# Turning each block by square transposes and DMAs, and another order in the head

### Which function is being tuned?

```python
w = np.exp(weight_gen - max over taps); w = w / (sum over taps + 1e-09)
x = einsum('bshk,bskhg->bshg', w, x_unf)            # 7 taps, 8 heads of 24
h = x @ moe_w_in;  x = (h - tanh(h)) @ moe_w_out
h = x @ moe2_w_in
g = (a0 + a1*h + a2*h**2 + a3*h**3) / (1 + abs(b0)*abs(h) + abs(b1)*h**2 + 1e-6)
out = g @ moe2_w_out
```

### What does the change do?

From block 1 on, TensorE turns nothing. VectorE transposes each token's 128 x 192 values in squares of 32 x 32 into `mixed_t`, and 32 DMAs a block carry the squares to their partitions, in `in_lo` and (twice) in `mid_rest`, from which ScalarE and VectorE split them. Within each group of 128 columns the tokens stand in another order than before, so block 0, still turned by TensorE, is written in that order too, and four DMAs store a block's result instead of one. The splits of the next input move from chunk 0 of the second half to chunks 4 (ScalarE) and 5 (VectorE).

In the head, the block's own rows are loaded before the rows of its neighbours and without the wait on the cleared rows. VectorE mixes the whole of block 0, from the last tap to the first. The first layer's up weights come in three pieces of columns, whose low parts GpSimd makes except for one. TensorE does 24 transposes of the identity before the turn of block 0 and 12 after it. The splits of the down weights move into the first chunks, and GpSimd takes two more mixing steps of block 2.

```diff
 def mix_step_of(...):
+    kk = LOOK - k if first_block else k       # used in place of k for taps and rows
...
 def load(blk):                                # blocks 0 and 1
-    sp.wait_ge(cleared, blk + 1)
+    if blk == 1:
+        sp.wait_ge(cleared, 2)
     sp.dma_start(x_rows[:, halo:, :]..., x_runs[:, 0:own * D])
+    if blk == 0:
+        sp.wait_ge(cleared, 1)
...
 # SyncE, body(n)
-    sp.dma_start(out_runs[:, bass.ds((n - 2) * (TPB * D), TPB * D)], res[:, :]).then_inc(stored, 16)
+    for t in range(TPB):
+        sp.dma_start(out_runs[:, bass.ds(((n - 2) * TPB + t) * D, D)].rearrange("(a i) d -> i a d", i=SQ),
+                     res[t * SQ:(t + 1) * SQ, :].rearrange("i (a d) -> i a d", d=D)).then_inc(stored, 16)
...
+if known(n, 0, NB - 1):
+    sp.wait_ge(turned, n + 2)
+    sp.wait_ge(hid1_ready, (n + 1) * NC)
+    for a_ in range(P // SQ):
+        cols, rows = slice(a_ * P, (a_ + 1) * P), slice(a_ * SQ, (a_ + 1) * SQ)
+        for b_ in range(D // SQ):
+            squares = mixed_t[rows, b_ * P:(b_ + 1) * P]
+            if b_ < P // SQ:
+                sp.dma_start(in_lo[0][b_ * SQ:(b_ + 1) * SQ, cols].bitcast(F32), squares).then_inc(in1_landed, 16)
+            else:
+                for first in (0, D1):
+                    row = first + b_ * SQ - P
+                    sp.dma_start(mid_rest[row:row + SQ, cols], squares).then_inc(in1_landed, 16)
...
 # ScalarE
 def input_high(blk):
-    act.wait_ge(turned, blk + 1)
-    nc.scalar.copy(in_hi[0][:, :], hid[:, 2, :]).then_inc(split1_hi, 1)
-    nc.scalar.copy(in_tail[0][0:D1, :], hid[0:D1, 3, :]).then_inc(split1_hi, 1)
+    act.wait_ge(in1_landed, blk * LANDED)
+    nc.scalar.copy(in_hi[0][:, :], in_lo[0][:, :].bitcast(F32)).then_inc(split1_hi, 1)
+    nc.scalar.copy(in_tail[0][:, :], mid_rest[:, :]).then_inc(split1_hi, 1)
...
-if half == 1 and cc == 0 and has1(n + 1):
+if half == 1 and cc == 4 and has1(n + 1):
     input_high(n + 1)
...
 # TensorE
+pe.wait_ge(mix_done, MIX_STEPS - 5)
+warm(24)
 pe.wait_ge(mixed_ready, 1)
-pe.wait_ge(share_ready, 1)
-turn(mixed)
+turn_0()
+warm(12)
...
-if half == 1 and cc == 0 and has1(n + 1):
-    pe.wait_ge(g1_ready, n * NC + HALF + 7)
-    pe.wait_ge(mixed_ready, n + 2)
-    turn(mixed)
...
 # VectorE
+def squares(blk, t):
+    if t == 0:
+        dve.wait_ge(mixed_ready, blk + 1)
+        wait(dve, in1_landed, (blk - 1) * LANDED)
+    turning = nc.vector.transpose(mixed_t[:, :].rearrange("p (b t i) -> p t b i", t=TPB, i=SQ)[:, t, :, :],
+                                  mix_sum[:, t * D:(t + 1) * D].rearrange("p (b i) -> p b i", i=SQ))
+    if t == TPB - 1:
+        turning.then_inc(turned, 1)
...
-mix(nc.vector, 0, tokens=slice(0, MIX_SHARE))
-weight_tail_low(nc.vector, 0, raw_up, cols=FIRST_COLS)
-weight_low(nc.vector, 0, raw_up, cols=FIRST_COLS)
-input_low(0)
-weight_tail_low(nc.vector, 0, raw_up, cols=REST_COLS, done=up_rest_ready, pieces=2)
-taps_centre(1)
+mix(nc.vector, 0)
+input_low_0()
+weight_tail_low(nc.vector, 0, raw_up, cols=SECOND_COLS, done=up_second_ready, pieces=2)
...
+if half == 1 and known(n, 0, NB - 1):
+    if isinstance(n, int) and n == 0:
+        pieces = {5: (0, 1), 6: (2, 3)}.get(cc, ())
+    else:
+        pieces = (cc - 1,) if 1 <= cc <= TPB else ()
+    for t in pieces:
+        squares(n + 1, t)
```

More of the change, by code:

```diff
@@ L13 @@
 LOOK = 6
+SQ = 32
 TPB = 4
@@ L16 @@
 LAG2 = 3
-MIX_SHARE = 3
 MIX_FIRST = 6
@@ L38, in taps_mlp_mlp_kernel @@
     ROWS = TPB + LOOK
+    LANDED = 16 * (P // SQ) * (D + D1) // SQ
     MIX_STEPS = 2 * K - 1
@@ L80, in taps_mlp_mlp_kernel @@
         mix_sum = sb("mix_sum", [P, TPB * D])
-        mixed = sb("mixed", [P, TPB * D])
+        mixed_t = sb("mixed_t", [P, TPB * D])
         res = sb("res", [P, TPB * D])
@@ L103, in taps_mlp_mlp_kernel @@
         up_ready = [sem("up_ready1"), sem("up_ready2")]
-        up_rest_ready = sem("up_rest_ready")
+        up_second_ready, up_rest_ready = sem("up_second_ready"), sem("up_rest_ready")
         down1_hi_ready, down1_ready = sem("down1_hi_ready"), sem("down1_ready")
@@ L107, in taps_mlp_mlp_kernel @@
             sem, ("tap_step", "tap_exp", "tap_norm", "taps_ready", "mix_done", "mixed_ready"))
-        share_done, share_ready = sem("share_done"), sem("share_ready")
-        turned, split1_hi, in1_ready = map(sem, ("turned", "split1_hi", "in1_ready"))
+        turned, in1_landed, split1_hi, in1_ready = map(
+            sem, ("turned", "in1_landed", "split1_hi", "in1_ready"))
         split2_hi, mid_split, in2_ready = map(sem, ("split2_hi", "mid_split", "in2_ready"))
@@ L122, in block_loads @@
         def block_loads(blk):
-            return 48 * (blk + 1) if isinstance(blk, int) and blk < 2 else blk * 16 + 80
+            return 48 * blk + 32 if isinstance(blk, int) and blk < 2 else blk * 16 + 64
         def iterations(eng, body):
@@ L171, in mix_step_of @@
                 eng.wait_ge(step, base + j)
-                wait(eng, turned, blk)
-                eng.tensor_tensor(mixed[:, own], total, product, ALU.add).then_inc(finished, 1)
+                eng.tensor_tensor(total, total, product, ALU.add).then_inc(finished, 1)
                 return
@@ L178, in mix_step_of @@
                 return
+            first_block = isinstance(blk, int) and blk == 0
             if j == 0:
                 eng.wait_ge(taps_ready, blk + 1)
-                eng.wait_ge(block_in, block_loads(blk))
-                wait(eng, finished, blk)
+                if first_block:
+                    eng.wait_ge(own0_in, 16)
+                else:
+                    eng.wait_ge(block_in, block_loads(blk))
+                wait(eng, turned, blk)
+            if first_block and j == 1:
+                eng.wait_ge(block_in, block_loads(0))
             if k >= 3:
@@ L185, in mix_step_of @@
             n_heads = (tokens.stop - tokens.start) * H
-            tap = taps[:, tokens.start * H:tokens.stop * H, k:k + 1].to_broadcast([P, n_heads, G])
-            rows = x_rows[:, tokens.start + k:tokens.stop + k, :].rearrange("p t (h g) -> p (t h) g", g=G)
+            kk = LOOK - k if first_block else k
+            tap = taps[:, tokens.start * H:tokens.stop * H, kk:kk + 1].to_broadcast([P, n_heads, G])
+            rows = x_rows[:, tokens.start + kk:tokens.stop + kk, :].rearrange("p t (h g) -> p (t h) g", g=G)
             dst = total if j == 0 else product
@@ L193, in mix @@
                 mix_step_of(eng, blk, j, **share)
-        FIRST_COLS, REST_COLS = slice(0, F // 4), slice(F // 4, F)
+        FIRST_COLS, SECOND_COLS, REST_COLS = slice(0, F // 4), slice(F // 4, F // 2), slice(F // 2, F)
         def weight_low(eng, i, raw, cols=slice(0, F), done=None, pieces=0):
@@ L205, in weight_tail_low, with by_token @@
                               ALU.subtract).then_inc(done or up_ready[i], 1)
+        def by_token(tile):
+            return tile.rearrange("p (a t i) -> p t a i", t=TPB, i=SQ)
         block = ctx.enter_context(nc.Block())
@@ L229, in _ @@
             load(0)
-            sp.dma_start(raw_up[:, 0, :], w_in1[0:P, :]).then_inc(raw1_in, 16)
-            for half in range(2):
-                sp.dma_start(raw_up[half * D1:(half + 1) * D1, 1, :], w_in1[P:D, :]).then_inc(raw1_in, 16)
+            for cols, landed in ((FIRST_COLS, raw1_in), (SECOND_COLS, raw1_second_in), (REST_COLS, raw1_rest_in)):
+                for half in range(2):
+                    sp.dma_start(raw_up[half * D1:(half + 1) * D1, 1, cols], w_in1[P:D, cols]).then_inc(landed, 16)
+                sp.dma_start(raw_up[:, 0, cols], w_in1[0:P, cols]).then_inc(landed, 16)
             sp.dma_start(raw_down, w_out1_v).then_inc(raw_down_in, 16)
             sp.wait_ge(mixed_ready, 1)
-            sp.wait_ge(share_ready, 1)
             load(1)
@@ L238, in _ @@
             sp.wait_ge(up_ready[0], 2)
+            sp.wait_ge(up_second_ready, 2)
             sp.wait_ge(up_rest_ready, 2)
@@ L250, in body @@
                     load(n + 2)
+                if known(n, 0, NB - 1):
[6 more added lines that the diff above has]
+                            if b_ < P // SQ:
+                                sp.dma_start(in_lo[0][b_ * SQ:(b_ + 1) * SQ, cols].bitcast(F32),
+                                             squares).then_inc(in1_landed, 16)
+                            else:
+                                for first in (0, D1):
+                                    row = first + b_ * SQ - P
+                                    sp.dma_start(mid_rest[row:row + SQ, cols], squares).then_inc(in1_landed, 16)
             iterations(sp, body)
-            sp.wait_ge(stored, 16 * NB)
+            sp.wait_ge(stored, 16 * TPB * NB)
         @block.gpsimd
@@ L261, in _ @@
                                     base=0, pattern=[[-1, P]], channel_multiplier=1).then_inc(ident_ready, 1)
-            mix(nc.gpsimd, 0, tokens=slice(MIX_SHARE, TPB), step=share_done, finished=share_ready)
+            weight_tail_low(nc.gpsimd, 0, raw_up, cols=FIRST_COLS)
```

(103 more changed lines are left out.)

6 lines of the change are left out of this document (3 added, 3 removed).

### Where does the old version spend its time?

How to read it: one execution, slowest core, us unless ns; L and a number is a source line. 1 busy time by engine, 2 the same in 40 slices (tenths; PEclk the granted TensorE clock), 3 DMA queues, 4 the chain that set the end, 5 groups by cost and what they waited for, 6 DMA issues and landing times.

```text
span 1313.0 us, 20487 instructions
## 1 busy us (share of the span) xinstructions
PE 1259.5 (96%) x6016; PEld 1069.2 (81%) x6016; DVE 1157.2 (88%) x1770; ACT 1199.4 (91%) x1940; POOL 977.1 (74%) x712
## 2 busy tenths in 40 slices
PE   1989999999999999999999999999999999999987
PEld 1668888888888888888888888888888888888765
DVE  6989988889998888988888998888989888898798
ACT  2479999999999999999999999999999999999987
POOL 5688797877879777788877878887787978744533
PEclk9999999999999999999999999999999999999989
DMA  8311000000100101010010101001010010000000
GB/s 191 100 34 34 1 28 20 12 33 12 33 0 12 33 12 33 0 45 0 12 33 12 33 0 33 13 12 33 12 33 0 12 33 12 1 1 13 1 12 13
DMA packets 12256, 31.57 MB, mean 24 GB/s; under 512 B 1220, under 2 KB 7490, under 8 KB 11712
## 3 DMA queue, kind: packets, MB, share of 16 engines
q1 hardware_dynamic: 11936, 31.19, 7.8%
q10 hardware_dynamic: 288, 0.00, 0.0%
HBM read 24.89 MB, written 6.29 MB: 24 GB/s over the span
## 4 chain that ended last, share of the span: by engine, by line
PE 89%; DVE 7%; POOL 1%; issue 1%; DMA 1%; ACT 0%; SPq 0%; DVEq 0%; POOLq 0%
PE acc L437 24%; PE hid L410 9%; PE hid L411 9%; PE hid L412 9%; PE hid L413 8%; PE hid L414 8%; PE acc L419 4%; PE acc L418 4%; PE acc L422 4%; PE acc L420 4%; PE acc L421 4%; DVE work L577 1%; DVE work L663 1%; DVE work L564 1%; DVE hid L571 1%
## 5 line engine op out<-in xcount | busy, mean ns | idle before, releaser
L272 POOL TENSOR_TENSOR g_lo<-g,g_hi 128x512 fp32r<-128x512 f32 x256 | 335.9, 1336 | 172.3 <-ACT g_hi L317 171.0
L287 POOL TENSOR_TENSOR work<-work 128x512 f32<-128x512 f32 x256 | 332.7, 1300 | 140.2 <-ACT work L374 137.8
L437 PE MATMUL acc<-down,work 128*128 128x192 f32 x2048 | 378.8, 328 | 7.6 <-DVE work L577 7.6
L437 PEld LDWEIGHTS acc<-down,work 128*128 128x128 f32 x2048 | 343.5, 190 | 38.9 <-DVE work L577 20.9
L410 PE MATMUL hid<-in_hi,up_hi 128*128 128x512 f32 x512 | 239.2, 467 | 13.4 <-DVE g L613 5.0
L613 DVE TENSOR_TENSOR g<-hid,g 128x512 f32<-128x512 f32 x256 | 174.7, 689 | 58.5 <-ACT g L346 57.2
L659 DVE TENSOR_TENSOR work<-work,hid 128x512 f32<-128x512 f32 x256 | 174.6, 682 | 56.9 <-ACT work L370 55.3
L374 ACT ACTIVATE work<-work,slope 128x512 f32<-128x512 f32 x256 | 208.0, 812 | 0.0
L412 PE MATMUL hid<-in_hi,up_lo 128*128 128x512 f32 x512 | 203.7, 398 | 0.0
L411 PE MATMUL hid<-in_lo,up_hi 128*128 128x512 f32 x512 | 203.5, 398 | 0.0
L413 PE MATMUL hid<-in_tail,up_tail_hi 128*128 128x512 f32 x512 | 203.3, 397 | 0.0
(11 more groups left out here) (75 smaller groups left out, 2041.0 us busy)
## 6 DMA issues: line engine op xcount, KB each, us to landing
x_rows<-in_x SPq DMA_DIRECT2D x14, 960.0 KB
out<-res SPq DMA_DIRECT2D x16, 384.0 KB, 2.3
work<-in_moe_w_in SPq DMA_DIRECT2D x2, 1024.0 KB, 11.3
work<-in_moe_w_in SPq DMA_DIRECT2D x4, 512.0 KB, 14.2
taps<-in_weight_gen SPq DMA_DIRECT2D x16, 112.0 KB, 2.0
work<-in_moe_w_out SPq DMA_DIRECT2D x1, 1536.0 KB, 23.8
down<-in_moe_w_out SPq DMA_DIRECT2D x1, 1536.0 KB, 10.3
x_rows<-in_x SPq DMA_DIRECT2D x1, 768.0 KB
```

Of the source, the lines that this page charges most:

```text
L272: nc.gpsimd.tensor_tensor(g1_lo[:, cc, :], g1[:, cc % G_SLOTS, :], g1_hi[:, cc, :].bitcast(F32), ALU.subtract).then_inc(lo1_ready, 1)
L287: nc.gpsimd.tensor_tensor(quad[:, jj % W_SLOTS, :], quad[:, jj % W_SLOTS, :], lin[:, jj % A_SLOTS, :], ALU.mult).then_inc(q_ready, 1)
L437: mm = nc.tensor.matmul(acc2[:, t // 2, t % 2 * D:(t % 2 + 1) * D], acts[:, t * P:(t + 1) * P], down2[:, c, :], start=(c == 0 and t % 2 == ...
```

### What were the times without the change?

| what | us |
|---|---|
| median of 3 runs | 1312.39 (1311.17 to 1314.13) |
| the profiled execution, its own time | 1314.82 |
| its span in the trace | 1313.0 |
| TensorE busy | 1259.5 (96%) |
| ScalarE busy | 1199.4 (91%) |
| VectorE busy | 1157.2 (88%) |
| GpSimd busy | 977.1 (74%) |

### Did it help?

New time over old: 1.105, so slower.

The changed kernel takes 1450.51 us (1449.33 to 1451.76) against 1313.25 us for the kernel before: 1.105 times as long (95% interval 1.103 to 1.106), 137 us slower. The profiled execution spans 1449.3 us against 1313.0 us.

A forecast was written before the change was run, and what follows sets the result against it. TensorE was taken to set the time, busy all 77.00 us of a steady stretch. 1312.4 less 12 us for the turns gave 1300 us, the head's loss covered by lighter first blocks; range 1293 to 1310 us.

The forecast's parts named there:

- the turn: Steady blocks, TensorE: a turn with the late next matmul takes 0.87 us; blocks 2 to 15 lose it, 12 us off.
- the price of an issue: Square DMAs in a block: two issues took 0.72 us, so 32 take some 11.5 us, ending with landing some 13.5 us later.
- still fits under 77 us: Steady block, VectorE: busy 68.29 us, gains four small transposes of 0.3 us each, and remains within TensorE's 77 us.
- The rival that was named: Every block: issues over 0.5 us each, input late, TensorE waits 2 us in each of 14 blocks: 1328 us; slower 0.11.
- Block 1's first up matmul: Block 1: ran at 76.82 us before; transposes, 11.5 us of issue, landing and both splits now end near 79 us.
- the 3.4 us of the forecast: Head: first up matmul from 30.43 us to 27 us, by VectorE alone, earlier rows and a warm TensorE.
- The extra microsecond for four stores at the end: End of the kernel: the four stores were put at 1 us lost.
- the 0.3 us that was estimated: VectorE's four small transposes: 0.3 us each, estimated from its 512-element operations of 0.68 us.

### Why was the prediction wrong?

The forecast was 1300 us and faster; it became 1450.5 us. **The main cause:** in every steady block ScalarE stands 4.5 us at the split of the next input, which the change put into the middle of the second half's chunk loop, because the 32 DMAs that bring the input are issued 0.63 us apart and land only then. The work that TensorE's next product needs stands behind the split in ScalarE's and VectorE's order. TensorE waits 100.3 us in all for it (7.6 us before), and comes back at the lower level of its clock (granted 0.50 after a wait of 4.91 us). With the splits moved from chunks 4 and 5 to chunk 6 and all 32 DMAs left, the kernel took 1351.7 us: 98.8 us of the 137 us were gone.

**Gone as forecast: the turn.** It was read as 0.87 us a block, and the rows after show the down matmul right behind the up matmul. A gain of some 12 us should then lie in the measured time, under the losses; no run shows it alone.

**The step that failed first: the price of an issue.** "Two issues took 0.72 us, so 32 take some 11.5 us": the forecast carried the price of the loads of neighbour rows from memory over to copies between SBUF partitions. These took 0.63 us each, 20.2 us for 32. The forecast had them landed 13.5 us after the last up matmul; they had landed at 21.4 us (667.3 to 688.7), and ScalarE asked at 17. So 13.5 would have been in time, and 21.4 was not. With eight DMAs for the same bytes ScalarE no longer waited in a steady block, and the kernel took 1388.7 us; that version leaves the columns out of order, so it shows the price and is no remedy.

**The second step that failed: "still fits under 77 us".** The forecast added VectorE's new work to its busy time and found room. Busy time over a whole block says that there is room somewhere, not that there is room at the chunk where the work is put. In the second half ScalarE goes from chunk to chunk without a gap, 3.13 us each, and VectorE's last correction of a chunk is used by TensorE at once (it ends at 693.68 us, and the product starts at 693.74 us). With eight DMAs, and so without a wait on them in any steady block, the kernel was still 76 us slower than before. Of that, 39.6 us went by keeping GpSimd away from one VectorE instruction, and 30.1 us by moving the splits to chunk 1 instead. Both together (with GpSimd's steps moved off chunk 1) came to 1341.5 us, with TensorE still waiting 1.17 us a block.

**A cost that was not in the sum: VectorE held by GpSimd.** The second subtraction of the split used to read one operand from PSUM and took 0.68 us in all 16 blocks. Now both operands lie in SBUF, and beside a GpSimd addition it took a median of 2.21 us, 0.69 us once GpSimd's addition was moved away. In the changed kernel itself moving that addition gave only 15.1 us, since the wait on the DMAs and the clock's fall stayed; with eight DMAs it gave 39.6 us, since TensorE's wait then fell from 3.35 to 1.80 us and, in the traced run, the clock no longer fell. The Trainium skill, in "SBUF — State Buffer", section "SBUF: two separate sides", says that VectorE with two SBUF inputs and GpSimd lock one pair of ports for a whole instruction; the trace agrees: the subtraction that began at 694.96 us ended 0.56 us after GpSimd's addition did.

**The rival that was named, and its price.** The forecast's way to a slower kernel was issues of over 0.5 us, with 2 us of waiting in each block: 1328 us. The condition held (0.63 us); the price was a quarter of the measured one, 8.3 us a block. The lateness alone was 4.5 us, and what follows from it was left out. In one block: TensorE's waits of 4.91 and 1.26 us, and about 2.2 us at the lower clock (eight matmuls 1.3 us and five 0.9 us longer), 8.4 us together; a period of 85.93 us is 8.9 us above the 77.0 us that I estimate for TensorE's work without the turn (the period of 77.90 us before, in which it never stood idle, less 0.87 us).

**Block 1 and the head.** Block 1's first up matmul was put near 79 us; it came at 93.69 us, by the same issue price (20 us of issues from 70.17 us on). With eight DMAs it came at 81.1 us. The changed head with the old turn took 1313.4 us, no change. The changed kernel's first up matmul came at 29.37 us, 1.06 us earlier and not the 3.4 us of the forecast (27 us). The first mixing step alone ran early, and the second still waited for the neighbours' rows (to 12.62 us). Then two of VectorE's mixing steps took 1.99 and 2.02 us beside GpSimd's work on the low parts of the weights, where others took 0.96 us: 2.1 us, nearly all that was missing. It is the same cost as in the split, read here from the trace alone; no run moved that work. The extra microsecond for four stores at the end was as forecast (0.9 us).

**What stays open.** With eight DMAs, and the splits either at chunk 1 with GpSimd's mixing steps moved or at chunk 6 with them unmoved, the kernel stays at 1341 us, 28 us over the kernel before. Some 5 us of it are block 1's, one is the store's, and 1.6 us a block remain. The waits that the traces show there (1.17 us before a product, 1.73 us before the first up matmul) are of that size. GpSimd has a part in both: at chunk 1 VectorE's first subtraction took 1.33 us beside a GpSimd multiplication, at chunk 6 the second took 1.94 us beside a mixing step, against 0.69 us alone. By these rows 0.64 of the 1.17 us and 1.25 of the 1.73 us would be its share, an estimate, since no run took GpSimd wholly out of the way at either place. VectorE's four transposes of 0.37 us a block and the later exponentials of the taps were not separated from the splits either.

### What carries over to other kernels?

Work moved off the bottleneck engine is paid for where it is put in the other engines' order: a wait in the middle of an in-order queue holds all that stands behind it, ready or not. So place a late input's first use behind the work that feeds the bottleneck, and look at the gaps of that very stretch, not at the busy share of a block. Price many small DMAs by their issue, on rows of the same kind of copy, and prefer few large ones where the layout allows it: an issue of 64 KB cost what one of 16 KB did. And when an operand moves from PSUM to SBUF, look at what GpSimd does beside that instruction.

### What did the runs show of the hardware?

Issuing a copy between SBUF partitions held the SyncE queue for a median of 0.591 us (240 issues of 16 KB), 0.63 us from one to the next; loads of 960 KB from memory took 0.373 us.

```profile
L276 SPq DMA_DIRECT2D in_lo<-mixed_t x240: 512/591/1675, 70.2 to 1289.4; - x120
...
L240 SPq DMA_DIRECT2D x_rows<-in_x x14: 372/373/433, 68.3 to 1172.3; - x14
```

After idle gaps of 4.91 us, and of 3.35 us with eight DMAs, TensorE came back with a granted clock of 0.50; after one of 1.80 us, with GpSimd's steps moved, with 1.00. So a further delay of VectorE cost more than its length. The length of the gap did not decide it alone. With eight DMAs and the splits at chunk 1, gaps of 2.40 to 2.42 us were followed by 0.54 in one block (eight matmuls of 2.77 us), by 0.81 in another and by 1.00 in a third. In the changed kernel the second gap of a block, when it was 1.83 to 1.96 us, brought the clock down again to 0.54 to 0.62 over the eight matmuls, in four blocks, whose periods were 87.2 to 87.4 us instead of some 85.9 us. VectorE's 32 x 32 transposes of 128 x 192 values took 0.37 us, near the 0.3 us that was estimated.
